# Spreading the start addresses of weights and activations in SBUF by multiples of 16 bytes

### What is the reference?

```python
# x (4, 4096, 192), weight_gen (4, 4096, 8, 7), w_gate/w_val (192, 1536), w_out (1536, 192)
w = exp(weight_gen - max(weight_gen, -1)); w = w / (sum(w, -1) + 1e-09)
out = einsum('bshk,bskhg->bshg', w, x_unf)      # x_unf: the 7 latest rows of x, by head
x = out.reshape(B * S, D)
rms = sqrt(mean(x * x, -1) + 1e-06)
xn = x / rms * rms_g
g = xn @ w_gate
silu = g * (1.0 / (1.0 + exp(-g)))
val = xn @ w_val
return silu * val @ w_out
```

### What does the change do?

The three slots of `w_hi` and `w_lo` get 12 unused elements (48 bytes) each behind their 1,536, and the rows of `xT` 4 unused elements (16 bytes) each behind their 512. `spare_w` (1,760 bytes) and `spare_x` (1,856 bytes) are never read or written: with the padding they move what is allocated behind the weights by 2,048 bytes, and what is allocated behind `xT` by 4,096. `prod_first`, a buffer of 3,072 bytes used ahead of the first tile only, now lies in the last part of `tap_max`. Everything allocated behind it (`y`, `xn`, `silu`, `h` and small tensors) moves by 1,024 bytes. No instruction is added or removed on the compute engines.

```diff
-        w_hi = sb("w_hi", [P, SLOTS, F], F32R)
-        w_lo = sb("w_lo", [P, SLOTS, F], F32R)
+        w_hi = sb("w_hi", [P, SLOTS, F + 12], F32R)
+        w_lo = sb("w_lo", [P, SLOTS, F + 12], F32R)
+        spare_w = sb("spare_w", [P, 440])
         wo = sb("wo", [P, FB, 2, D], F32R)
-        xT = sb("xT", [P, 2, SLOTS, 2, N], F32R)
+        xT_rows = sb("xT_rows", [P, 2, SLOTS, 2, N + 4], F32R)
+        xT = xT_rows[:, :, :, :, 0:N]
+        spare_x = sb("spare_x", [P, 464])
...
-        prod_first = sb("prod_first", [P, J * D])
+        prod_first = tap_max[:, TOK * H - J * D:]
...
-        first_prods = (prod[:], flat(y[:, 0, :, :]), flat(y[:, 1, :, :]), xn[:], prod_first[:],
+        first_prods = (prod[:], flat(y[:, 0, :, :]), flat(y[:, 1, :, :]), xn[:], prod_first,
                        flat(h[:])[:, 0:J * D], flat(silu[:])[:, 0:J * D])
```

### What did one profiled run look like?

One profiled execution on the slowest core, in us unless ns is written; L12 is line 12 of the kernel. 1 busy time (PEld: TensorE's weight loads), 2 busy tenths in 40 slices (PEclk: granted clock), 3 DMA queues, 4 the chain that ended last, 5 costly groups with the idle time before them and its releaser, 6 DMA issues.

```text
span 1273.4 us, 32479 instructions
## 1 busy us (share of the span) xinstructions
PE 1259.5 (99%) x13544; PEld 1244.2 (98%) x13544; DVE 1004.1 (79%) x1520; ACT 660.9 (52%) x1422; POOL 44.7 (4%) x75
## 2 busy tenths in 40 slices
PE   8999999999999999999999999999999999999998
PEld 6889999999999999999999999999999999999998
DVE  6989988888788888788787787877777877877643
ACT  4555555565446555445564455554455554455543
POOL 1000000000000000000000000000000000000000
PEclk8999999999999999999999999999999999999999
DMA  9101321221211212212212212212112112121010
GB/s 288 45 19 52 109 61 38 69 66 48 69 48 48 69 50 64 57 41 67 70 45 70 57 39 69 69 45 70 55 41 70 52 62 57 42 66 39 14 39 14
DMA packets 19734, 76.29 MB, mean 60 GB/s; under 512 B 3212, under 2 KB 4876, under 8 KB 19464
## 3 DMA queue, kind: packets, MB, share of 16 engines
q1 hardware_dynamic: 18764, 72.78, 19.0%
q10 hardware_dynamic: 828, 1.47, 0.5%
HBM read 38.06 MB, written 12.58 MB: 40 GB/s over the span
## 4 chain that ended last, share of the span: by engine, by line
PE 93%; DVE 3%; DMA 1%; ACT 1%; issue 1%; ACTq 0%; POOL 0%; DVEq 0%
PE up_ps L804 60%; PE out_ps L844 23%; PE out_ps L848 10%; DMA raw<-in_moe_w_val 1%; DVE h L686 1%; PE up_ps L753 1%; DVE prod L224 1%; DVE y L226 1%; DVE h_lo L711 0%; ACT xn L409 0%; DMA taps<-in_weight_gen 0%; ACTq L372 0%; ACT xn L401 0%; POOL inv_rms L336 0%; ACT silu L469 0%
## 5 line engine op out<-in xcount | busy, mean ns | idle before, releaser
L804 PE MATMUL up_ps<-xT,w_hi 64*128 64x512 f32 x4608 | 815.9, 390 | 1.6 <-DVE h L686 0.8
L804 PEld LDWEIGHTS up_ps<-xT,w_hi 64*128 64x128 f32 x4608 | 535.9, 184 | 8.7 <-issue 3.0
L804 PE MATMUL up_ps<-xT,w_lo 64*128 64x512 f32 x2304 | 507.5, 387 | 0.0
L844 PE MATMUL out_ps<-wo,h_hi 64*128 64x384 f32 x3072 | 461.6, 354 | 2.0 <-DVE h_lo L711 1.1
L848 PE MATMUL out_ps<-wo,h_lo 64*128 64x192 f32 x3072 | 437.4, 247 | 0.0
L686 DVE TENSOR_TENSOR h<-up_ps,silu 128x512 f32<-128x512 f32 x384 | 264.5, 689 | 187.2 <-ACT silu L469 185.1
L487 ACT ACTIVATE h_hi<-h 128x512 fp32r<-128x512 f32 x380 | 239.9, 631 | 329.4 <-DVE h L686 329.3
L848 PEld LDWEIGHTS out_ps<-wo,h_lo 64*128 64x128 f32 x3072 | 368.5, 187 | 0.4
L844 PEld LDWEIGHTS out_ps<-wo,h_hi 64*128 64x128 f32 x3072 | 363.8, 184 | 3.4 <-DVE last L638 1.5
L469 ACT ACTIVATE silu<-up_ps 128x512 f32<-128x512 f32 x384 | 228.7, 595 | 243.1 <-PE up_ps L804 236.9
L711 DVE TENSOR_TENSOR h_lo<-h,h_hi 128x512 fp32r<-128x512 f32 x384 | 263.3, 686 | 35.2 <-ACT h_hi L487 34.8
(11 more groups left out here) (76 smaller groups left out, 305.8 us busy)
## 6 DMA issues: line engine op xcount, KB each, us to landing
x_buf<-in_x SPq DMA_DIRECT2D x30, 960.0 KB, 4.7
xT<-xT SPq DMA_DIRECT2D x90, 256.0 KB, 3.8
result<-last SPq DMA_DIRECT2D x32, 384.0 KB, 2.3
taps<-in_weight_gen SPq DMA_DIRECT2D x1, 3136.0 KB, 20.8
raw<-in_moe_w_gate SPq DMA_DIRECT2D x3, 384.0 KB, 9.5
raw<-in_moe_w_val ACTq DMA_DIRECT2D x3, 384.0 KB, 11.2
last<-in_moe_w_out SPq DMA_DIRECT2D x1, 1152.0 KB, 18.8
x_first<-in_x SPq DMA_DIRECT2D x2, 384.0 KB, 7.7
```

The source lines that it names most:

```text
L804: mm = nc.tensor.matmul(ps[:, banks, :], w[rows, s, cols], xT[rows, t, s, part, :], start=(at == 0), stop=ends)
L844: nc.tensor.matmul(out_ps[:, j, 0:2 * D], h_hi[rows, g % HB, cols], wo[rows, g, :, :].rearrange("p a d -> p (a d)"), start=(g == 0 and k < ...
```

### How fast was the old version?

| | us |
|---|---|
| median of 3 executions | 1274.73 (1274.24 to 1275.72) |
| span of the profiled execution | 1273.4 |
| TensorE matmuls busy (PE) | 1259.5, 99% |
| TensorE weight loads busy (PEld) | 1244.2, 98% |
| VectorE busy (DVE) | 1004.1, 79% |
| ScalarE busy (ACT) | 660.9, 52% |
| GpSimd busy (POOL) | 44.7, 4% |

### Faster or slower?

Slower: a run takes 1.2% more time than it did.

The changed kernel takes 1290.54 us (median of 4, 1289.44 to 1292.39) against 1275.06 us for the kernel before (median of 4; a fourth execution moved it from the 1274.73 us of three). The ratio is 1.0119, 95% interval 1.0105 to 1.0133: 15.5 us slower.

What follows compares the result with a forecast made beforehand. The prediction took TensorE, mostly its up projection, to bound the kernel. It subtracted 1.4 ns a pair on 3,456 pairs: 1,274.7 - 4.8 = 1,270 us, range 1,256 to 1,278 us.

Steps and rivals of the forecast that it cites:

- TensorE alone sets the end: Whole program: TensorE sets the end almost alone, idle about ten microseconds; the up projection is 60% of the chain that ended last.
- the effect would be on the up projection: Up projection: 3,456 pairs of matmuls at 226 ns, 780 us of the program; the projection down should stay.
- some 12 ns of a pair: Up projection: a pair takes 226 ns against 213 ns for 512 columns at 2.4 GHz; the excess is 42 us in all.
- spreading the starts takes 1.4 ns a pair: Up projection: fewer meetings of weight load and stream in one partition's memory remove 4.8 us over 3,456 pairs; faster 0.48.
- The strongest way to the other side: Up projection: reads off a 64-byte boundary cost an extra access or meet loads more often, 3 ns a pair, 1,285 us; slower 0.20.
- the 12 ns have nothing to do with addresses: Up projection: the excess per pair is unrelated to addresses and the time stays at 1,274.7 us; within 0.2% 0.32.
- wo and h keep their offsets modulo 2,048: Projection down: it reads other tiles whose offsets modulo 2,048 stay, so its time should stay.
- the copies of x don't matter: Copies between partition halves: two runs of 2,048 bytes for one of 4,096, landing in 3.8 us, off the path.
- the moved product buffer and the small tensors don't matter: Off the path: the aliased product buffer is used only before the first tile, and vector operations keep their shapes.

### Why was the prediction wrong?

The main cause: before the change, every slot of the weights and every row of x began at the same place modulo 2,048 bytes, and the padding broke this. The distance between the row of x that TensorE streams and the weights that it loads for the next pair was then, for most pairs, no longer a multiple of 512 bytes, and each pair of matmuls of the up projection took about 4 ns more, on 3,456 pairs. With placement alone changed, and every instruction kept (a block is 9 pairs; the ratios were taken on the same chip, on which the kernel before took 1274.87 to 1275.06 us):

| kernel | us | ratio to before (95%) | block of 9 pairs, ns |
|---|---|---|---|
| before the change | 1275.06 | 1 | 2061 |
| changed (48 and 16 bytes of padding, x at +32) | 1290.54 | 1.0119 (1.0105 to 1.0133) | 2099 |
| weights padded by 48 bytes, x not | 1288.19 | 1.0114 (1.0082 to 1.0145) | 2088 |
| rows of x padded by 16 bytes, weights not | 1289.80 | 1.0109 (1.0084 to 1.0135) | 2095 |
| both padded by 64 bytes | 1290.06 | 1.0117 (1.0094 to 1.0140) | 2101 |
| no padding; x, wo and h 32 bytes off, weights not | 1294.65 | 1.0156 (1.0131 to 1.0180) | 2107 |
| no padding, no offset | 1274.43 | 0.9998 (0.9989 to 1.0008) | 2061 |
| no padding; weights, x, wo and h all 32 bytes off | 1275.38 | 1.0003 (0.9993 to 1.0013) | 2061 |

Only the kernels in which all distances between weights and x are multiples of 512 bytes are fast. The absolute place does not matter: with everything 32 bytes off the kernel took 1275.38 us, and with the weights alone put back to their old place 1294.65 us. Inside one trace the same shows: with the rows of x alone padded, the two buffers of x lie 96 bytes off a multiple of 2,048 from each other, and the same step on the same weights took 227.5 ns with one and 233.4 ns with the other.

Point by point:

- That TensorE alone sets the end, and that the effect would be on the up projection: right. PE waited for nothing new, and the period of a tile grew from 38.66 to 39.16 us, 0.50 x 31 = 15.5 us. The measured difference of the medians is 15.5 us. TensorE's idle time before was 1273.4 - 1259.5 = 13.9 us and not about ten, which changes nothing.
- That some 12 ns of a pair are neither work nor a wait, and that a part of it is two reads which meet because they begin at the same offset, so that spreading the starts takes 1.4 ns a pair, 4.8 us: this is the step that failed, in its sign. The three kernels with equal starts are the fastest of the eight measured, 1274.4 to 1275.4 us, and the other five took 1288 to 1295 us. With the starts spread, or with one common distance of 32 bytes, a pair took 3 to 5 ns more (2,088 to 2,107 ns a block for 2,061). The 12 ns came from a count of columns at full clock; nothing in the rows tied them to addresses, and no placement tried made a block shorter than 2,061 ns. What they are stays open.
- The strongest way to the other side was 3 ns a pair and 1,285 us. Its sign was right and its size near: 38 ns a block of nine is 4.2 ns a pair, 14.6 us on 3,456 pairs, of the 15.5 us measured. Its reason, reads off a 64-byte boundary, is refuted: with 64 bytes of padding, where every slot and row starts on such a boundary, the kernel took 1290.06 us, and with everything 32 bytes off it took 1275.38 us. The range ended at 1,278 us, and so left out a rival that had been priced, with one chance in five on the slower side.
- That, nearly as likely as the gain, the 12 ns have nothing to do with addresses and the time stays: it did not stay. Addresses alone made 15.5 us. Whether the 12 ns of the kernel before have to do with addresses is not shown.
- That wo and h keep their offsets modulo 2,048: wrong as a fact, since the allocator's rounding to 32 bytes put them 32 bytes off, but without effect. The projection down takes 2,251 ns before and 2,254 ns after for 32 matmuls (medians). wo and h moved together, so the distance between them stayed.
- That the copies of x don't matter: right. The packets of the DMA queue that carries them rose from 18,764 to 24,524, the 5,760 runs more that 90 copies of 64 partitions make, and a copy landed in 3.9 us for 3.8. With the weights alone padded, where the rows of x lie one behind the other again, the kernel was slow all the same (1288.19 us).
- That the moved product buffer and the small tensors don't matter: right; with them moved and nothing else changed modulo 2,048 the kernel took 1274.43 us.

The Trainium skill, "SBUF — State Buffer", section "Who interferes with whom", gives TensorE two independent read ports, one for the moving operand and one for the weight load, and says that TensorE never waits on anyone. As far as the other engines go, nothing here speaks against it: with y, silu and h moved the kernel took 1274.43 us. If TensorE's two reads were independent of each other, the distance between their addresses could make no difference. With the weights 32 bytes nearer or further the time moved by 19.3 us, and there the measurement decides. Where the two meet is not shown.

What is shown and what is argued: it is shown that the distance between the tensors of the weights and of x, and not the place of either, decides whether the up projection is slow. (Where x moved by 32 bytes, wo and h moved with it. With the rows of x alone padded, wo and h stayed at multiples of 2,048 bytes, and the kernel took 1289.80 us.) That the cause is the weight load of a coming matmul meeting the stream of the present one is argued: these are the only reads of the two tensors by TensorE in the slowed stretch, but no record shows a stalled read. The length of a single pair can't be told from this distance: with the weights alone padded, two steps with the same distance of 48 bytes took 234 and 225 ns, and one with distance zero took 230 ns. And it stays open whether some distance other than zero is faster; distances of 32 bytes and mixtures in steps of 16 and of 64 bytes were tried.

### What carries over to other kernels?

Where TensorE is the limit and its pairs of weight load and matmul run without a gap, the relative placement of the two operands in a partition is a parameter of its own, worth over 1% here. Keep both at equal starts modulo the step of the blocks (512 bytes here, with slots and rows at multiples of 2,048 bytes from each other) until a measurement says otherwise, and read the addresses of the built program, for an allocator's rounding can put a carefully computed filler off. To judge such a change read the distances between starts of matmuls and not busy sums: the weight loads' busy time fell by 60 us in the kernel that was 15 us slower.

### What did the runs show of the hardware that was not expected?

- From a distance of zero, shifts by multiples of 512 bytes cost nothing. The blocks of the hidden dimension shift the weights by 512 bytes each against x. In the kernel before, the odd blocks (shifts of 512 and 1,536 modulo 2,048) take 2,040 to 2,044 ns, and five of the six even ones (0 and 1,024), which come behind the projection down, 2,076 ns. The sixth comes behind a projection with transposes in it and takes 2,103 ns. Multiples of 64 bytes are not equivalent: the odd blocks take 2,080 to 2,093 ns with 64 bytes of padding. From a distance of 32 bytes a shift by 1,024 does show: the even blocks take 2,110 and 2,120 ns in turn.
- The cost does not add up: 13.3 us for the weights' padding alone, 14.9 us for that of x, 15.5 us for both with x 32 bytes further. Even at the lower ends of their intervals the two alone make 0.82% + 0.84% = 1.66%, over the 1.33% at the upper end for both.
- The delay between the two matmuls of a pair is no measure of the speed. It is 57 ns before, 23 ns in the changed kernel, 57 ns in the slowest kernel and 10 ns with everything 32 bytes off, which is as fast as before.
